# First attention: own banks for half of the scores, another order of loads, roundings and first value products; sums of the third batch of weight units stored at other places

**Profile.** The page is one execution under the profiler, slowest core; times in us unless marked ns, Lnnn a source line. Parts: engine busy times, 40 slices in busy tenths (PEclk is TensorE's granted clock), DMA queues, the critical chain, the costliest instruction groups (busy, mean ns, idle before and its releaser), DMA issues.

```text
span 661.6 us, 14071 instructions
## 1 busy us (share of the span) xinstructions
PE 651.8 (99%) x5143; PEld 622.2 (94%) x5143; DVE 529.0 (80%) x1166; ACT 360.8 (55%) x903; POOL 246.3 (37%) x273
## 2 busy tenths in 40 slices
PE   8899999999999999999999999999999999999998
PEld 4689998999899989999999999989999999999998
DVE  5878866797788857998885785596999799898883
ACT  6887874678268845235653443245684354444440
POOL 0554632536063538179346455223001412113021
PEclk9999999999999999999999999999999999999999
DMA  8760008000620141127543758769952826517301
GB/s 293 264 242 3 1 3 311 4 2 2 232 101 2 40 164 34 56 80 239 198 154 127 248 200 284 247 194 362 315 173 78 298 73 243 170 47 294 90 19 54
DMA packets 49939, 98.25 MB, mean 149 GB/s; under 512 B 4688, under 2 KB 33232, under 8 KB 47312
## 3 DMA queue, kind: packets, MB, share of 16 engines
q1 hardware_dynamic: 49024, 96.05, 42.5%
q0 software_dynamic: 704, 1.21, 0.7%
q10 hardware_dynamic: 144, 0.11, 0.1%
HBM read 64.83 MB, written 32.52 MB: 147 GB/s over the span
## 4 chain that ended last, share of the span: by engine, by line
PE 92%; DMA 3%; DVE 2%; issue 1%; ACT 1%; SPq 0%; POOL 0%; DVEq 0%; POOLq 0%
PE pair L1980 17%; PE pair L1982 16%; PE pair L1981 16%; PE pair L1766 10%; PE pair L1768 10%; PE pair L1767 10%; PE pair L1790 3%; PE pair L1823 3%; PE pair L1805 3%; DMA sums_scratch<-w_raw 2%; PE pair L1841 1%; DVE stage L1620 1%; DMA hid_scratch<-stage 1%; PE pair L1892 1%; PE pair L1891 1%
## 5 line engine op out<-in xcount | busy, mean ns | idle before, releaser
L1980 PE MATMUL pair<-xf_hi,w_hi 128*128 128x288 f32 x896 | 265.8, 297 | 1.9 <-DVE stage L1620 1.9
L1981 PE MATMUL pair<-xf_lo,w_hi 128*128 128x288 f32 x896 | 264.3, 295 | 0.0
L1982 PE MATMUL pair<-xf_hi,w_lo 128*128 128x288 f32 x896 | 263.4, 294 | 0.0
L1980 PEld LDWEIGHTS pair<-xf_hi,w_hi 128*128 128x128 f32 x896 | 167.9, 187 | 3.4 <-DVE stage L1620 2.9
L1982 PEld LDWEIGHTS pair<-xf_hi,w_lo 128*128 128x128 f32 x896 | 168.7, 188 | 0.0
L1981 PEld LDWEIGHTS pair<-xf_lo,w_hi 128*128 128x128 f32 x896 | 168.2, 188 | 0.0
L1173 ACT ACTIVATE xf_hi<-res 128x576 fp32r<-128x576 f32 x140 | 94.1, 683 | 90.2 <-PE pair L1982 73.2
L1620 DVE TENSOR_TENSOR stage<-pair,stage 128x576 f32<-128x576 f32 x136 | 100.8, 753 | 41.0 <-PE pair L1982 29.8
L573 DVE TENSOR_TENSOR xf_lo<-res,xf_hi 128x576 fp32r<-128x576 f32 x140 | 110.8, 802 | 12.8 <-ACT xf_hi L1173 12.4
L1047 POOL TENSOR_TENSOR xr<-xr,stage 128x576 f32<-128x576 f32 x16 | 33.6, 2102 | 165.5 <-DVE stage L1620 165.4
L1265 ACT ACTIVATE stage<-stage 128x576 f32<-128x576 f32 x64 | 43.5, 683 | 80.7 <-DVE stage L1620 80.7
(11 more groups left out here) (147 smaller groups left out, 1281.0 us busy)
## 6 DMA issues: line engine op xcount, KB each, us to landing
hid_scratch<-stage SPq DMA_DIRECT2D x64, 288.0 KB, 3.3
res<-hid_scratch SPq DMA_DIRECT2D x16, 1152.0 KB, 7.1
w_raw<-w_ff_dram SPq DMA_DIRECT2D x16, 512.0 KB, 4.1
v_sb<-vW_dram SPq DMA_DIRECT2D x16, 384.0 KB, 6.7
xr<-x_scratch SPq DMA_DIRECT2D x16, 288.0 KB, 3.0
k_sb<-kT_dram SPq DMA_DIRECT2D x15, 304.0 KB, 6.5
q_sb<-qT_dram SPq DMA_DIRECT2D x15, 288.0 KB, 6.2
out_dram<-xr SPq DMA_DIRECT2D x15, 288.0 KB, 3.4
```

The costliest lines, as they stand in the source:

```text
L1980: pe.matmul(dst, wh, xh, start=(start and x == 0), stop=False)
L1981: pe.matmul(dst, wh, xl, start=False, stop=False)
L1982: last = pe.matmul(dst, wl, xh, start=False, stop=(stop and x == n - 1))
```

**Old kernel.**

| | before |
|---|---|
| median of 3 runs | 662.05 us (660.69 to 662.75) |
| the profiled execution's own time | 663.46 us |
| its span in the profile | 661.6 us |
| TensorE (PE) busy | 651.8 us, 99% |
| VectorE (DVE) busy | 529.0 us, 80% |
| ScalarE (ACT) busy | 360.8 us, 55% |
| GpSimd (POOL) busy | 246.3 us, 37% |
| PE in the chain that ended last | 92% |
| PE's longest waits in total | 1.9 us for DVE's L1620, 1.3 us for DVE's L1359, 1.3 us for the first memset |

**Reference program.**

```python
def _attn_ref(q, k, v):                       # B, H, S, D = 4, 8, 576, 64
    scores = (1 / sqrt(D)) * np.matmul(q, k.transpose(0, 1, 3, 2))
    rel = pos[:, None] - pos[None, :]
    mask_local = (rel >= 0) & (rel < 32)                          # heads 0 to 3
    mask_strided = (rel >= 0) & (pos[None, :] % 32 == pos[:, None] % 32)   # heads 4 to 7
    scores = np.where(masks, scores, -1e9)
    attn = np.exp(scores - np.max(scores, axis=-1, keepdims=True))
    return np.matmul(attn / (np.sum(attn, axis=-1, keepdims=True) + 1e-09), v)

def _moe_ref(x, w_in, g_ln, w_sg, b_sg, w_out):                   # x is (4, 576, 512), w_in (512, 1024)
    u, v = np.split(gelu_tanh(x @ w_in), 2, axis=-1)
    v_n = (v - mean(v)) / np.sqrt(var(v) + 1e-06) * g_ln
    v_s = np.einsum('ts,bsd->btd', w_sg, v_n) + b_sg[None, :, None]
    return x + (u * v_s) @ w_out

def _moe2_ref(x, g_ln, w_ch1, w_ch2):                             # w_ch1 (512, 2048), w_ch2 (2048, 512)
    xn = (x - mean(x)) / np.sqrt(var(x) + 1e-06) * g_ln
    return x + np.maximum(xn @ w_ch1, 0.0) @ w_ch2
```

**Modification.** The scores of steps 1, 3, 5 and 7 of the first attention go to banks 6 and 7, and the scores of step s (2 to 8) wait for the maxima of step s-2. The rest of the first pair's keys is loaded from ScalarE's queue. The loads of the two halves of `w_in` wait until the keys of the second, and of the last, pair are there. VectorE rounds the attention's results one step sooner, the first weight chunk at step 4 and the third at step 9; the eight first value products are spread over steps 7 to 14, one to a step, and the warm-up matmuls change with them. In the hidden part the sums of units 4 and 5 are stored at the ends of locksteps 9 and 10, and the loads for units 6 and 7 come later in locksteps 10 and 11.

```diff
--- before.py
+++ after.py
@@ -73,10 +73,11 @@
 NGELU = NS + 2 * GC
 NMIX = 2 * GC
 NOUT = 2 * KC
-SOLO_SPLIT = {5: (0,), 7: (1,), 8: (2,), 10: (3,)}
-SOLO_ROUND = {2 * PER_PAIR: 0, 3 * PER_PAIR: 1, 4 * PER_PAIR: 2}
+SOLO_SPLIT = {4: (0,), 7: (1,), 9: (2,), 10: (3,)}
+SOLO_ROUND = {5: 0, 8: 1}
 SOLO_WIN_ACT = {12: (0, 1), 14: (2, 3)}
 WIN_HALVES = (slice(GATE, 2 * GATE), slice(0, GATE))
+SOLO_APART = (1, 3, 5, 7)
 EARLY = 4
 NQ_FIRST, NK_FIRST = 2 * QB, 2 * QB + STRIDE
 
@@ -156,10 +157,10 @@
 SOLO_LAG = LAG + 1
 SOLO_STEPS = TWINS + SOLO_LAG
 
-SOLO_V = {8: ((0, 0), (0, 1)), 9: ((0, 2), (0, 3)), 11: ((1, 0), (1, 1)), 12: ((1, 2), (1, 3))}
+SOLO_V = {7 + i: ((i // (NS - 1), i % (NS - 1)),) for i in range(2 * (NS - 1))}
 
 def warm_steps(s):
-    return 3 if s < LAG else 2 if s < min(SOLO_V) else 0
+    return 2 if s == 0 else 3 if s < LAG else 2 if s < min(SOLO_V) else 0
 
 
 REST_V = [(k, s) for k in range(KC) for s in range(NS - 1) if (k, s) not in sum(SOLO_V.values(), ())]
@@ -573,11 +574,11 @@
             engine.tensor_tensor(xf_lo[:, slot, :, :], form_source(g), xf_hi[:, slot, :, :].bitcast(F32),
                                  ALU.subtract).then_inc(xl_ready, 1)
 
-        def scores_at(s, j, h):
+        def scores_at(s, j, h, alone=False):
 
             _, nq, nk, _, _, _ = BLOCKS[2 * s + j]
             first = (2 * (s % 2) + j) * P
-            return bank[h][0:nq, first:first + nk]
+            return bank[h + (6 if alone and s in SOLO_APART else 0)][0:nq, first:first + nk]
 
         pT_bank = bank[2]
 
@@ -635,17 +636,18 @@
             def load_qkv(b, first=False):
                 for pair in range(PAIRS):
                     if first and pair == PAIRS // 2:
+                        sp.wait_ge(k_in[1], 16)
                         load_win(0)
-                    nq, nk = 0, 0
+                    nq = 0
                     if first and pair == 0:
-                        nq, nk = NQ_FIRST, NK_FIRST
+                        nq = NQ_FIRST
                         sp.dma_start(q_sb[:, 0, 0:nq], qT[b, :, 0, 0:nq]).then_inc(q_first, 16)
                         sp.dma_start(mask_raw[:, 0:2 * P], masks[:, 0:2 * P]).then_inc(mask_in, 16)
                     sp.dma_start(q_sb[:, pair, nq:S], qT[b, :, pair, nq:S]).then_inc(q_in[pair], 16)
-                    sp.dma_start(k_sb[:, pair, nk:KPAD], kT[b, :, pair, nk:KPAD]).then_inc(k_in[pair], 16)
                     if first and pair == 0:
                         sp.dma_start(eye_f[:], eye).then_inc(eye_in, 16)
                         continue
+                    sp.dma_start(k_sb[:, pair, :], kT[b, :, pair, :]).then_inc(k_in[pair], 16)
                     for i in range(2) if first and pair == 1 else (pair,):
                         blocks = slice(2 * PER_PAIR * i, 2 * PER_PAIR * (i + 1))
                         sp.dma_start(v_sb[:, blocks, :], vW[b, :, blocks, :]).then_inc(v_in[i], 16)
@@ -653,6 +655,7 @@
                         sp.dma_start(mask_raw[:, 2 * P:3 * P], masks[:, 2 * P:3 * P]).then_inc(class_mask_in, 16)
 
             load_qkv(0, first=True)
+            sp.wait_ge(k_in[PAIRS - 1], 16)
             load_win(1)
             sp.dma_start(wsg_raw, w_sgT[:, 0:NS - 1, :]).then_inc(wsg_in, 16)
             sp.dma_start(wsg_raw_last, w_sgT[:, NS - 1, :]).then_inc(wsg_in, 16)
@@ -785,10 +788,10 @@
                     if m == 3:
                         load_raw2(0)
                         load_raw2(1)
-                    if m in (6, 8, 10):
-                        store_sums({6: 0, 8: 1, 10: 4}[m])
-                    if m in (9, 11):
-                        load_raw2({9: 4, 11: 7}[m])
+                    if m in (6, 8):
+                        store_sums({6: 0, 8: 1}[m])
+                    if m == 9:
+                        load_raw2(4)
                     if n == B - 1 and q in (1, 2):
                         load_rest(UNITS + 2 * q - 2)
                         load_rest(UNITS + 2 * q - 1)
@@ -804,21 +807,25 @@
                         load_hidden(0, 3)
                     if m == 9:
                         store_sums(3)
-                    if m in (8, 10):
-                        load_raw2({8: 3, 10: 6}[m])
+                    if m == 8:
+                        load_raw2(3)
                     if m > 0:
                         store_hidden(m, 2, 3)
-                    if m in (6, 9):
-                        load_raw2({6: 2, 9: 5}[m])
-                    if m in (8, 10, 12, 13):
-                        store_sums({8: 2, 10: 5, 12: 6, 13: 7}[m])
+                    if m in (6, 9, 11):
+                        load_raw2({6: 2, 9: 5, 11: 7}[m])
+                    if m in (8, 12, 13):
+                        store_sums({8: 2, 12: 6, 13: 7}[m])
                     if m == B * LOCKSTEPS - 1:
                         load_rest(2 * UNITS - 2)
                         load_rest(2 * UNITS - 1)
                     store_hidden(m, 3, 1)
                     if n == B - 1:
                         load_x(0, q)
+                    if m == 10:
+                        load_raw2(6)
                     store_hidden(m, 4, 2)
+                    if m in (9, 10):
+                        store_sums({9: 4, 10: 5}[m])
                     if m == 1:
                         save_x(B - 1)
                     if m in (5, 6, 9):
@@ -997,8 +1004,8 @@
             split_win(0, 0)
             split_x(0, 0)
             split_win(0, 1)
+            split_x(0, 1)
             split_win(0, 2)
-            split_x(0, 1)
             split_win(0, 3)
             place_short(0, PAIRS - 2)
             place_short(0, PAIRS - 1)
@@ -1241,12 +1248,15 @@
                     rest_high(g)
 
             act.dma_start(k_sb[:, 0, 0:NK_FIRST], kT[0, :, 0, 0:NK_FIRST]).then_inc(k_first, 16)
+            act.dma_start(k_sb[:, 0, NK_FIRST:KPAD], kT[0, :, 0, NK_FIRST:KPAD]).then_inc(k_in[0], 16)
             for s in range(SOLO_STEPS):
                 if LAG <= s < STEPS:
                     copy_pT(0, s - LAG)
+                if s == SOLO_LAG + PER_PAIR - 1:
+                    copy_x(0, s - SOLO_LAG, quad=False)
                 if s < TWINS:
                     exps(0, s)
-                if s >= SOLO_LAG and s % 2 == SOLO_LAG % 2:
+                if s >= SOLO_LAG and s % 2 == SOLO_LAG % 2 and s != SOLO_LAG + PER_PAIR - 1:
                     copy_x(0, s - SOLO_LAG, quad=False)
                 for c in SOLO_WIN_ACT.get(s, ()):
                     round_win(c)
@@ -1356,7 +1366,7 @@
                 for j in range(2):
                     mask = mask_b[0:nq, BLOCKS[2 * s + j][5], 0:nk]
                     for h in range(2):
-                        last = dve.tensor_tensor_reduce(out=probs_at(s, j, h), in0=scores_at(s, j, h),
+                        last = dve.tensor_tensor_reduce(out=probs_at(s, j, h), in0=scores_at(s, j, h, not quad),
                                                         in1=mask, scale=-SCALE, scalar=3.0e38, op0=ALU.add,
                                                         op1=ALU.min, accum_out=stat_at(neg_max, s, j, h))
                     last.then_inc(max_ready, 1)
@@ -1590,12 +1600,13 @@
                     maxima(0, s, quad=False)
                 if 1 <= s <= TWINS:
                     normalise(0, s - 1)
+                if s == TWINS:
+                    round_x(0, PAIRS - 2, quad=False)
+                    split_x(0, PAIRS - 2)
                 if s >= SOLO_LAG and s % 2 != SOLO_LAG % 2:
                     copy_x(s - SOLO_LAG)
                 if s in SOLO_ROUND:
                     round_x(0, SOLO_ROUND[s], quad=False)
-                    if SOLO_ROUND[s] == PAIRS - 2:
-                        split_x(0, PAIRS - 2)
                 for i in SOLO_SPLIT.get(s, ()):
                     split_win(*divmod(i, KC))
             round_x(0, PAIRS - 1, quad=False)
@@ -1774,8 +1785,11 @@
                     pe.matmul(bank[4][:, :], warm[:, 0:P], warm[:], start=True, stop=True)
 
             def scores(b, s, first=False):
-                if s >= 1 and (first or s % 2 == 0):
-                    pe.wait_ge(max_ready, b * NT + 2 * s)
+                if first and 2 <= s <= max(SOLO_APART) + 1:
+                    pe.wait_ge(max_ready, 2 * (s - 1))
+                elif s >= 1 and (first or s % 2 == 0):
+                    if not (first and s == 1):
+                        pe.wait_ge(max_ready, b * NT + 2 * s)
                 if first and s == 0:
                     pe.wait_ge(q_first, 16)
                     pe.wait_ge(k_first, 16)
@@ -1787,7 +1801,7 @@
                     pair, nq, nk, q0, k0, _ = BLOCKS[2 * s + j]
                     for h in range(2):
                         rows = slice(h * D, (h + 1) * D)
-                        last = pe.matmul(scores_at(s, j, h), q_sb[rows, pair, q0:q0 + nq],
+                        last = pe.matmul(scores_at(s, j, h, first), q_sb[rows, pair, q0:q0 + nq],
                                          k_sb[rows, pair, k0:k0 + nk], start=True, stop=True)
```

**Effect.** About level: a run takes 0.29% less time than it did.

| | before | after |
|---|---|---|
| median of 16 runs | 660.80 us (659.73 to 663.46) | 659.22 us (658.78 to 660.84) |
| ratio of after to before | | 0.9971, 95% interval 0.9960 to 0.9983 |
| the profiled execution's own time | 663.46 us | 659.25 us |
| its span in the profile | 661.6 us | 657.4 us |
| TensorE (PE) busy | 651.8 us | 649.9 us |

The kernel is faster by 0.29%, which is 1.9 us by the ratio and 1.6 us by the medians. The two profiled executions differ by 4.2 us: the profile of before is of its slowest run of the 16. So the two profiles show where time can be lost, but not how much a usual run loses.

The account below looks back on a forecast made before the run. The prediction took TensorE to bound the kernel nearly everywhere. It counted 2.1 us (0.6 + 1.0 + 0.5) in the first attention and 1.7 us in the hidden part: 662.05 - 3.8 = 658.2 us, between 655.8 and 660.8.

Parts of the forecast that it names:

- the 3.8 us that were forecast: Whole kernel: 2.1 us from the first attention plus 1.7 us from the hidden part, taken off 662.05 us.
- TensorE bounds the kernel and only its time without useful work can be won: Nearly everywhere in the kernel; the change acts on both places with such time, the first attention and the hidden part.
- a queue of stores stalls TensorE near 430 us: Hidden part: SyncE's queue stands 7.5 us at unit 6's load, VectorE waits 5.3 us, TensorE loses 1.9 us.
- this is worth 1.7 us: Hidden part: sums stored before the large reload and the load behind three stores remove the wait, counted as 1.7 us.
- ScalarE and VectorE set the pace of the first attention: First attention: ScalarE busy 3.86 of 4 us early and 3.00 later, VectorE 3.33 and 3.17.
- banks of their own for the scores win ScalarE's gaps, 1.0 us: First attention after the second step: separate banks win only ScalarE's remaining gaps, 0.14 to 1.00 us in 4; counted 1.0 us.
- the 2.1 us of the whole term: First attention: 0.6 us at the start, 1.0 us from ScalarE's gaps and 0.5 us from rounding, about 2.1 us.
- 0.6 us come at the start: First attention, second step: earlier keys and separate score banks win most of ScalarE's 0.69 us idle; counted 0.6 us.
- 0.5 us come from the rounding of the third pair ahead of a copy: End of first attention: VectorE idles 1.53 us before a copy; rounding the third pair ahead frees perhaps 0.5 us.
- The risk that the forecast named: First attention: seventh step may start 2 us late, VectorE wait another 2 us for a weight chunk, ending at 662.3 us.

**Why the forecast of 658.2 us came out 1.0 us too low.**

The main cause of the measured outcome is two separate gains: a stall of TensorE behind SyncE's queue near 430 us is gone, and the second half of the first attention is shorter. With only the stores of the hidden part moved the kernel takes 660.08 us in place of 660.86 us, 0.8 us less; adding the rest of the change brings it to 659.22 us, another 0.86 us less, which is about what the traces show at the end of the first attention (36.88 us before, 36.00 us after). In the other order the split is less sharp: the changes of the first attention alone give 660.42 us, and the stores then 1.2 us. The intervals are wide (0.3 to 2.2 us for the stores alone, -0.4 to 1.6 us for the first attention alone), so that the two gains are equal is not shown. The sum, 1.6 us by the medians and 1.9 us by the ratio, is about half of the 3.8 us that were forecast. The forecast also started from 662.05 us, the median of three runs, where 16 runs give 660.80 us. From 660.80 us it would have been 657.0 us, 2.2 us too low. So it came within 1.0 us partly by luck: a start that was 1.25 us too high hid more than half of an error of 2.2 us in the gain.

**That TensorE bounds the kernel and only its time without useful work can be won** held. From 60 us on, the trace after shows no named wait of TensorE.

**That a queue of stores stalls TensorE near 430 us, and that the new order removes it** held. The load into the sums' buffer waited 7.5 us for the store of the sums, the hidden stores behind it were late, VectorE waited 5.3 us for one, and TensorE waited in turn. After the change the load's longest wait is 1.7 us and the other two waits are gone.

**That this is worth 1.7 us** was mis-sized. The profiled run of before was the slowest of 16, 663.46 us against a median of 660.80 us, and its block of matmuls that has the stall took 3.4 us longer than after (3.0 us of it by the 23 matmuls missing in 20 us), not the 1.9 us that the idle time shows. In a usual run the stall is much smaller: with the old order of stores a second profile, of a run of 659.32 us, shows TensorE waiting only 0.2 us. In that profile VectorE was 2.8 us late at almost no cost to TensorE, in that of before it was 5.3 us late at the full one. That differences of this size in when the DMAs land make the spread is read from these two profiles; the runs with the old order of stores and the new first attention spread over 3.1 us (658.77 to 661.84 us). The term is 0.8 us by the stores moved alone and 1.2 us by the stores put back. That the stores remove most of the run-to-run spread follows from the same runs: the middle half of the times spans 2.1 to 2.5 us in the three sets of runs of the kernel before and 2.2 us with the old order put back, against 0.4 to 0.8 us in the six kernels with the new order.

**That ScalarE and VectorE set the pace of the first attention, and that banks of their own for the scores win ScalarE's gaps, 1.0 us,** is the step that failed. It took a high share of busy time for the limit. ScalarE filled its gaps in part (busy 22.11 of 24 us in place of 20.83), and the end of the first attention moved by 0.88 us, not by the 2.1 us of the whole term. With half of the exponentials left out, 5.3 us less work for ScalarE in 24 us, the kernel took 659.15 us, the same; the 0.5 us that this won by the sixth step were lost to a wait of 1.33 us for the third pair's keys, and behind that nearly nothing was won. With VectorE's normalising multiplication left out it took 657.90 us. In the kernel after, TensorE goes through a fixed order per step (scores, transposes, one value product, values) that takes about 2.2 us of its own from the eighth step on (0.49 + 0.51 + 0.72 + 0.48 us from the ninth step's scores on), and the one thing it still waits for there is normalised probabilities from VectorE: 1.5 us in three waits, with a fourth of 0.3 us at 8.8 us. The profile calls these waits "issue" and names no engine; each ends 0.1 us behind a multiplication of VectorE. The forecast counted none, though the trace of before has 1.0 us in two such waits. That TensorE's own order is the limit once they are gone shows in the run without the multiplication, whose steps start about 2.2 us apart from the seventh to the twelfth, with no wait of TensorE between them.

**That 0.6 us come at the start,** from keys issued sooner and scores in banks of their own, held only for the first steps. The scores of the third step start 0.88 us earlier and those of the sixth 0.39 us earlier, but those of the seventh start at 16.75 us, as before (16.73 us), since they wait for keys. In the profiles of before and after, then, nothing of the gain comes from the first six steps: from the seventh step's scores to the end of the first attention it is 20.15 us before and 19.25 us after. Changed there are the places of VectorE's roundings and of the first value products; no run separates them. The banks by themselves are worth about 0.3 us by the medians, which is not clear of noise: with shared banks the kernel took 659.52 us (659.08 to 661.26 us). The Trainium skill, "DMA: Bandwidth & Descriptors", section "Issuing engines are not separate DMA queues", says that loads issued by different engines share the same DMA engines and that a second issuer saves only the time of the issue. The trace agrees: the rest of the first keys is issued 0.94 us earlier (1.16 in place of 2.10 us), and the second step's scores start only 0.3 us earlier, now waiting 0.39 us for queries; in the profile with the first attention changed alone they start 0.8 us earlier (5.62 in place of 6.38 us), again by less than the issue.

**That 0.5 us come from the rounding of the third pair ahead of a copy** was not tested by itself. The 1.53 us of VectorE's idle time in front of that copy are gone and the rounding stands there; TensorE is busy from 32 to 36 us throughout.

**The risk that the forecast named,** a seventh step up to 2 us late for queries and keys that stand behind weights, did occur, and it was small: the seventh step waits 0.59 us for keys in the trace after, and starts where it did before. VectorE waits for no weight chunk. Taking this wait away alone wins nothing: with these keys issued ahead of the weights the wait is gone, the scores start at 16.38 us, and the kernel takes 659.12 us against 659.22 us, since TensorE then waits longer for VectorE, 2.6 us in place of 1.8 us.

**What to carry to other kernels.**

When the profiled execution is slower than the median, look for a wait on a DMA in it before taking its idle times as a usual run's, and size the term by the median. A stall that comes and goes needs more than three runs before its cost can be read. A queue that issues both urgent stores and loads that wait for a buffer should have the urgent stores first: here that is worth about 1 us and most of the spread. In a chain of engines that are all about 90% busy, none of the shares tells which one sets the pace; leave out part of one engine's work and see whether the end moves, and look in the same trace whether a wait for something else, here the keys, has swallowed the saving.

**What was not expected of the hardware.**

An interruption of a dense row of matmuls costs more than the idle time that the trace shows: near 430 us, four gaps with 1.94 us of idle time cost 3.0 us by the count of matmuls, as each matmul is drawn 295 ns long in a row that advances by 134 ns, and the first matmul behind a gap is drawn 400 ns long. The landing of the same store depends on what stands ahead of it: the store of one unit's weight sums took 10.3 us before, and 8.9 us with the old order put back, directly behind a reload of 1152 KB; it took 5.2 us after and 4.9 us with the stores moved alone, directly ahead of that reload. And the third pair's keys, in the same place of the same queue, let the seventh step's scores start at 16.75 us in the profile after and at 17.86 us in that of the kernel with shared banks.
